# A gated linear attention with two MLPs: reads and state products with 48 columns of weights in place of 64

## The chip, the cores and the metric

The program runs on one core of a Trainium2 chip. The metric is the time of one execution on the device in microseconds. Lower is better.

## The reference

A gated linear attention (4 batches, 8 heads, 768 tokens, 48 values a head) is followed by two MLPs over its 3072 tokens.

```python
batch, n_heads, seq, head_dim = (4, 8, 768, 48)
for t in range(S):
    cur = np.einsum('bhd,bhe->bhde', u[None] * kt, vt)
    y[:, :, t] = np.einsum('bhd,bhde->bhe', rt, state + cur)
    state = wt[:, :, :, None] * state + np.einsum('bhd,bhe->bhde', kt, vt)
x = y.transpose(0, 2, 1, 3).reshape(B * S, H * D)
h = x @ w_in                          # 384 -> 2048
x = (h * clip(h + 3, 0, 6) / 6) @ w_out   # 2048 -> 384
out = ((x @ w1) * (x @ w2) @ w3) @ w_out2   # 384 -> 1024 -> 1024 -> 384
```

## The kernel before, in words

**The attention** is cut into 24 chunks of 128 tokens (6 a batch), numbered g, and 12 groups of two chunks, numbered p. Eight heads make four pairs (a). In SBUF and PSUM a pair's first head takes rows 0 to 47 and its second head rows 64 to 111 (`D` = 48, `HB` = 64, `HP` = 112). Within a chunk the matrix A (which token reads which, with the decays between them) is built in five levels; a level is a set of products of r and k (line 1097) whose result VectorE or ScalarE copies into the tile `A_own`, and before each level VectorE scales k and r by decays (line 791). After the levels come three more steps of a group: `TURN` (k is transposed, line 1112), `READ_A` (chunk 2p is read, then both chunks' state products) and `READ_B` (chunk 2p+1 is read).

**A read** (`read`, line 1133) has for each pair and head one matmul with v as the weights and A as the moving operand: y of 128 tokens goes to `ps_att`, which the profile names `ps_acc`. Where the chunk takes a state from the one before (20 of 24), eight more matmuls with the state as weights add r times the state (line 1141). **A state product** (`new_states`, line 1155) has turned k as weights and v as the moving operand. The last chunk of a batch leaves no state, so four groups of twelve have 8 such matmuls and eight have 16. Every matmul of float32 shows as two records in the profile.

In lines 1133 and 1155 each head's weights have 64 columns: 48 of its own and 16 that follow in `v_sb` or `k_turned` (for the last head a pad of zeros). So rows 48 to 63 and 112 to 127 of the result are written as well. Line 1141 and line 1097 have no more columns than their result needs. Nothing downstream uses rows 48 to 63 of y: `y_copy` (ScalarE) copies rows 0 to 111 of `ps_att`, and the DMAs of `move_x` take each head's 48 rows out of `y_sb`. `update` (VectorE, line 908) adds rows 0 to 111 of the state products to the decayed state, and line 1141 reads each head's 48 rows of it.

**The first MLP** runs in 96 slots beside the attention. In slot n TensorE has the attention step of that slot, then `project(n - 1)` (18 matmuls, `ps_acc<-g_hi,w_out_hi` and its kin, lines 1061 to 1063), then `hidden(n + 2)` (18 matmuls, `ps_h`). ScalarE and VectorE turn `ps_h` into `gated`, `g_hi` and `g_lo` between them. Group p's eight steps take eight slots, twelve slots ahead of the MLP's count: the first group and part of the second are done before slot 0, while weights are loaded. The last read is in slot 83. **The second MLP** follows with nothing of the attention beside it (w3 times w_out2 is formed once at the start, line 1220). The order on each engine is written out by hand, and engines wait for each other by semaphores.

Of the kernel before, what the change touches and what calls it, by code (L numbers as in the profile page):

```python
# [11 lines left out]
B, H, S, D = 4, 8, 768, 48  # L12
# [4 lines left out]
HB = 64  # L17
HP = HB + D
C = 128
# [20 lines left out]
TURN, READ_A, READ_B = LEVELS, LEVELS + 1, LEVELS + 2  # L40
# [32 lines left out]
def updates(g):  # L73

    return g + 1 - (g + 1) // CB


def leaves_state(g):
    return g % CB != CB - 1


def takes_state(g):
    return g % CB != 0
# [14 lines left out]
def gated_linear_attention_two_mlps(nc, rT, kT, wT, r, k, v, w, u, w_in, w_out, w1, w2, w3T, w_out2,  # L98
# [3 lines left out]
    with ctx:  # L102
        cursor = [0]

        def sb(name, shape, dt=F32):
            size = 1 if dt == U8 else 4
            for n in shape[1:]:
                size *= n
            t = at(name, shape, dt, cursor[0])
            cursor[0] += (size + 31) // 32 * 32  # L110
            assert base + cursor[0] <= nc.sbuf_usable_end, (name, cursor[0])
            return t
# [37 lines left out]
        A_own = sb("A_own", [P, 2, 2, PAIRS, C])  # L150
        v_sb = sb("v_sb", [P, 2 * DM + V_PAD])
        k_turned = sb("k_turned", [P, 2, K_TURNED])
# [39 lines left out]
        ps_att = ps_acc[:, KT, :]  # L192
# [80 lines left out]
        def flat(x):  # L273
            return x[:].rearrange("d a t -> d (a t)")
# [19 lines left out]
        def banks_of(p, step):  # L294

            if p == 1 and step in (1, 3):
                return ps_acc[:, 0:2, :]
            if p > 0 or step == 1:
                return ps_lv[:]
            return ps_acc[:, 2:4, :] if step in (2, 4) else ps_acc[:, 0:2, :]  # L300
# [758 lines left out]
        def _(pe):  # L1059
# [5 lines left out]
            def cols_of(p, c, a):  # L1065
                return slice(a * GT + c * C, a * GT + (c + 1) * C)
# [50 lines left out]
            def read(g):  # L1117

                p, c = divmod(g, 2)
                if c == 0:  # L1120
                    pe.wait_ge(v_loaded, 16 * (p + 1))
                if g == 0:
                    pe.wait_ge(zeroed, 2)
                if p == 0:
                    pe.wait_ge(a_started, g + 1)
                if g > 0:
                    pe.wait_ge(y_out, g)
                if takes_state(g):
                    pe.wait_ge(state_new, updates(g - 1))
                for a in range(PAIRS):  # L1130
                    for h in range(2):
                        first = c * DM + (2 * a + h) * D
                        last = nc.tensor.matmul(  # L1133
                            ps_att[h * HB:(h + 1) * HB, a * C:(a + 1) * C],
                            v_sb[:, first:first + HB], A_own[:, h, c, a, :],
                            start=(a == 0), stop=not takes_state(g), skip_group_check=True)
                if takes_state(g):
                    for a in range(PAIRS):
                        for h in range(2):
                            rows = slice(h * HB, h * HB + D)  # L1140
                            last = nc.tensor.matmul(  # L1141
                                ps_att[rows, a * C:(a + 1) * C], state[g % 2][rows, a, :],
                                flat(r_sb[p % 2])[rows, cols_of(p, c, a)],
                                start=False, stop=True, skip_group_check=True)
                last.then_inc(y_done, 1)

            def new_states(p):
                for c in range(2):
                    g = 2 * p + c
                    if leaves_state(g):  # L1150
                        pe.wait_ge(k_turns_out, updates(g))
                        for a in range(PAIRS):
                            for h in range(2):
                                first, at_col = c * DM + (2 * a + h) * D, a * HP + h * HB
                                last = nc.tensor.matmul(
                                    banks_of(p, READ_A)[h * HB:(h + 1) * HB, c, a * D:(a + 1) * D],
                                    k_turned[:, c, at_col:at_col + HB], v_sb[:, first:first + D],
                                    start=(a == 0), stop=True, skip_group_check=True)
                        last.then_inc(state_products, 1)

            def attention(p, step):
                if step < LEVELS:
                    level_products(p, step)
                elif step == TURN:
                    turn(p)
                elif step == READ_A:
                    read(2 * p)
                    new_states(p)
                else:
                    read(2 * p + 1)  # L1170
# [193 lines left out]
```

## Time and profile before

| | |
|---|---|
| median of 3 runs | 935.88 us (934.26 to 936.74) |
| the profiled execution | 930.96 us |
| its span, first to last instruction | 929.2 us |
| TensorE busy | 905.5 us, 97% |
| weight loads of TensorE busy | 815.5 us, 88% |
| VectorE busy | 554.9 us, 60% |
| ScalarE, GpSimd busy | 314.3 us, 268.9 us |
| granted TensorE clock, mean | 0.993 |

The span is what the trace shows of the profiled execution; 1.8 us of its time lie outside. "Busy" for TensorE is the union of the matmul records, whose ends overlap the next record's start, so spacing of starts, not the duration of one, tells what a matmul costs in a row of them.

### The profile page before, as it was taken

The numbers are of one execution on the slowest core, as the hardware profiler recorded it, in microseconds if no ns is written. First come the engines' busy times: TensorE is split into PE (matmuls) and PEld (weight loads), VectorE is DVE, ScalarE is ACT, GpSimd is POOL, SyncE is SP. The second block draws the span as 40 slices with busy tenths as digits, with TensorE's granted clock in tenths as the row PEclk, the third lists the DMA queues.
The fourth block names the chain that finished last, engine by engine and source line by source line (L and its number), as shares of the span: only waits on it lengthen the run. The fifth ranks groups of instructions, "written<-read, shape, count | busy, mean of one in ns | idle before, by whom it ended". The sixth has DMA issues, their size and how long they took to land.

```text
span 929.2 us, 22908 instructions
## 1 busy us (share of the span) xinstructions
PE 905.5 (97%) x9992; PEld 815.5 (88%) x9992; DVE 554.9 (60%) x746; ACT 314.3 (34%) x508; POOL 268.9 (29%) x209
## 2 busy tenths in 40 slices
PE   8898989999999999999999999999999999999998
PEld 4566889999999999989999999998888888888887
DVE  5888996878687888787888753552222221322221
ACT  0324433343433343333334343543122222222212
POOL 0665736363536363636363600000000000000000
PEclk9989999999999999999999999999999999999999
DMA  9996524343434444334344101531020202000000
GB/s 299 339 287 210 151 71 144 95 147 106 133 95 126 122 125 117 117 105 128 109 123 118 40 21 35 167 123 52 1 68 1 68 1 68 1 35 1 5 30 34
DMA packets 62482, 93.29 MB, mean 100 GB/s; under 512 B 7927, under 2 KB 48462, under 8 KB 62382
## 3 DMA queue, kind: packets, MB, share of 16 engines
q1 hardware_dynamic: 59390, 88.16, 31.5%
q10 hardware_dynamic: 2992, 3.67, 1.3%
q8 instruction: 78, 1.28, 0.6%
q14 instruction: 22, 0.18, 0.1%
HBM read 76.07 MB, written 11.01 MB: 94 GB/s over the span
## 4 chain that ended last, share of the span: by engine, by line
PE 78%; DVE 12%; POOL 2%; DMA 2%; issue 2%; SPq 1%; ACT 1%; DVEq 0%; POOLq 0%
PE ps_acc L1061 11%; PE ps_acc L1062 9%; PE ps_acc L1063 9%; PE ps_h L1063 9%; PE ps_h L1062 9%; PE ps_h L1061 9%; PE ps_lv L1062 4%; PE ps_lv L1063 4%; PE ps_lv L1061 4%; PE ps_lv L1097 3%; DVE k_sb L791 2%; DVE r_sb L791 2%; PE ps_acc L1133 2%; PE ps_acc L1141 2%; DVE A_own L882 2%
## 5 line engine op out<-in xcount | busy, mean ns | idle before, releaser
L527 POOL TENSOR_TENSOR tok_a<-tok_a 128x384 f32<-128x384 f32 x126 | 169.2, 1369 | 208.7 <-DMA tok_a<-in_k 208.7
L570 ACT ACTIVATE g_hi<-gated 128x512 fp32r<-128x512 f32 x144 | 91.0, 632 | 248.6 <-PE ps_acc L1063 124.5
L1061 PE MATMUL ps_acc<-g_hi,w_out_hi 128*128 128x256 f32 x576 | 170.2, 296 | 0.0
L1061 PE MATMUL ps_h<-x_hi,w_in_hi 128*128 128x256 f32 x576 | 162.8, 283 | 3.1 <-ACT w_out L570 3.1
L1062 PE MATMUL ps_h<-x_hi,w_in_lo 128*128 128x256 f32 x576 | 162.7, 283 | 0.0
L1063 PE MATMUL ps_h<-x_lo,w_in_hi 128*128 128x256 f32 x576 | 162.6, 282 | 0.0
L1062 PE MATMUL ps_acc<-g_hi,w_out_lo 128*128 128x256 f32 x576 | 162.0, 281 | 0.0
L1063 PE MATMUL ps_acc<-g_lo,w_out_hi 128*128 128x256 f32 x576 | 161.4, 280 | 0.0
L1043 DVE TENSOR_TENSOR gated<-gated,ps_lv 128x512 f32<-128x512 f32 x48 | 33.0, 688 | 188.5 <-PE ps_lv L1063 188.5
L1061 PEld LDWEIGHTS ps_acc<-g_hi,w_out_hi 128*128 128x128 f32 x576 | 108.3, 188 | 5.2 <-issue 2.0
L968 DVE TENSOR_TENSOR g_lo<-gated,g_hi 128x512 fp32r<-128x512 f32 x96 | 76.8, 800 | 59.9 <-ACT g_hi L570 59.9
L1061 PEld LDWEIGHTS ps_h<-x_hi,w_in_hi 128*128 128x128 f32 x576 | 109.3, 190 | 3.5 <-ACT w_out L570 3.3
L1062 PEld LDWEIGHTS ps_h<-x_hi,w_in_lo 128*128 128x128 f32 x576 | 109.3, 190 | 0.1
L1063 PEld LDWEIGHTS ps_h<-x_lo,w_in_hi 128*128 128x128 f32 x576 | 109.3, 190 | 0.0
L1063 PEld LDWEIGHTS ps_acc<-g_lo,w_out_hi 128*128 128x128 f32 x576 | 108.6, 189 | 0.0
L1062 PEld LDWEIGHTS ps_acc<-g_hi,w_out_lo 128*128 128x128 f32 x576 | 108.4, 188 | 0.0
L671 ACT ACTIVATE gated<-ps_h,three 128x512 f32<-128x512 f32 x96 | 66.0, 687 | 114.9 <-PE ps_h L1063 114.4
L960 DVE SCALAR_TENSOR_TENSOR gated<-gated,ps_h 128x512 f32<-128x512 f32 x96 | 65.4, 681 | 48.5 <-ACT gated L671 48.4
L791 DVE TENSOR_TENSOR r_sb<-r_sb,totals 112x512 f32<-112x512 f32 x72 | 67.2, 934 | 0.0
L791 DVE TENSOR_TENSOR k_sb<-k_sb,totals 112x512 f32<-112x512 f32 x72 | 66.5, 923 | 0.0
L570 ACT ACTIVATE gated<-ps_h 128x512 f32<-128x512 f32 x48 | 28.7, 598 | 111.6 <-PE ps_h L1063 111.6
L1097 PEld LDWEIGHTS ps_lv<-r_sb,k_sb 48*32 48x32 f32 (+3 forms) x3456 | 47.5, 121 | 19.8 <-issue 12.3
(94 smaller groups left out, 1607.8 us busy)
## 6 DMA issues: line engine op xcount, KB each, us to landing
tok_a<-in_r SPq DMA_DIRECT2D x21, 768.0 KB, 4.2
tok_a<-in_w SPq DMA_DIRECT2D x21, 384.0 KB, 4.8
v_sb<-in_v SPq DMA_DIRECT2D x12, 384.0 KB, 3.8
x_scratch<-x_out SPq DMA_DIRECT2D x12, 384.0 KB, 4.3
x_in<-x_scratch SPq DMA_DIRECT2D x6, 768.0 KB, 6.1
tok_a<-in_k SPq DMA_DIRECT2D x22, 192.0 KB, 5.0
out<-x_out SPq DMA_DIRECT2D x5, 768.0 KB, 4.0
x_sb<-y_sb SPq DMA_DIRECT2D x138, 24.0 KB, 2.3
```

The source lines that it names most:

```text
L527: return nc.gpsimd.tensor_tensor(dst, x, y, ALU.mult)
L570: return nc.scalar.activation(dst, src, ACT.Copy, **scale)
L671: nc.scalar.activation(gated[n % 2][:], ps_h[n % 2][:], ACT.Relu, bias=three[:]).then_inc(relu_done, 1)
L791: return nc.vector.tensor_tensor(dst, x, y, ALU.mult)
L882: nc.vector.copy_predicated(halves(A_own[0:rows].rearrange("s h c a t -> s (h c a t)"), size)[:, :, 1, :], lmask[0:rows, step, :, :].rearr ...
L960: nc.vector.scalar_tensor_tensor(out=gated[n % 2][:], in0=gated[n % 2][:], scalar=6.0, in1=ps_h[n % 2][:], op0=ALU.min, op1=ALU.mult).then ...
L968: nc.vector.tensor_tensor(g_lo[n % 2][:], gated[n % 2][:], g_hi[n % 2][:].bitcast(F32), ALU.subtract).then_inc(g_lo_done, 1)
L1043: nc.vector.tensor_tensor(gated[n % 2][:], gated[n % 2][:], ps_lv[:, n % 2, :], ALU.mult).then_inc(ab_made, 1)
L1061: nc.tensor.matmul(psum, hi, moving_hi, start=start, stop=False)
L1062: nc.tensor.matmul(psum, lo, moving_hi, start=False, stop=False)
L1063: return nc.tensor.matmul(psum, hi, moving_lo, start=False, stop=stop)
L1097: last = nc.tensor.matmul(psum[s0 + i:s0 + i + count, h, at_col:at_col + span // 2] .rearrange("s (n l) -> s n l", l=size), k_g[rows, s + ...
```

## The change

The weights of the reads under A and of the state products are 48 columns wide, and the results 48 rows high. The count of instructions, their order, the waits, the moving operands and all other lines stay.

```diff
@@ read(g)
                     for h in range(2):
                         first = c * DM + (2 * a + h) * D
                         last = nc.tensor.matmul(
-                            ps_att[h * HB:(h + 1) * HB, a * C:(a + 1) * C],
-                            v_sb[:, first:first + HB], A_own[:, h, c, a, :],
+                            ps_att[h * HB:h * HB + D, a * C:(a + 1) * C],
+                            v_sb[:, first:first + D], A_own[:, h, c, a, :],
                             start=(a == 0), stop=not takes_state(g), skip_group_check=True)
@@ new_states(p)
                                 first, at_col = c * DM + (2 * a + h) * D, a * HP + h * HB
                                 last = nc.tensor.matmul(
-                                    banks_of(p, READ_A)[h * HB:(h + 1) * HB, c, a * D:(a + 1) * D],
-                                    k_turned[:, c, at_col:at_col + HB], v_sb[:, first:first + D],
+                                    banks_of(p, READ_A)[h * HB:h * HB + D, c, a * D:(a + 1) * D],
+                                    k_turned[:, c, at_col:at_col + D], v_sb[:, first:first + D],
                                     start=(a == 0), stop=True, skip_group_check=True)
```

On TensorE's queue nothing moves. From the first read to level 0 of group 1 the rows of before are these (weight columns x moving columns, and how many in a row):

```order
L1133 MATMUL ps_acc<-A_own,v_sb 64x128 x8
L1155 MATMUL ps_acc<-v_sb,k_turned 64x48 x16
L1220 MATMUL ps_h<-w_out_sb,w3T_sb_108 128x384 x4
L1133 MATMUL ps_acc<-A_own,v_sb 64x128 x8
L1141 MATMUL ps_acc<-r_sb_69,state_80 48x128 x8
L1097 MATMUL ps_lv<-r_sb_70,k_sb_72 60x32 x32
```

and those of the change at the same place:

```order
L1133 MATMUL ps_acc<-A_own,v_sb 48x128 x8
L1155 MATMUL ps_acc<-v_sb,k_turned 48x48 x16
L1220 MATMUL ps_h<-w_out_sb,w3T_sb_108 128x384 x4
L1133 MATMUL ps_acc<-A_own,v_sb 48x128 x8
L1141 MATMUL ps_acc<-r_sb_69,state_80 48x128 x8
L1097 MATMUL ps_lv<-r_sb_70,k_sb_72 60x32 x32
```

Only the first number of lines 1133 and 1155 differs, here and at every later read.

## Rows read from the trace of the kernel before

**Rows 1.** Page: busy time, share of span, instructions; granted clock by slices

```profile
PE 905.5 (97%) x9992; PEld 815.5 (88%) x9992; DVE 554.9 (60%) x746; ACT 314.3 (34%) x508; POOL 268.9 (29%) x209
PEclk9989999999999999999999999999999999999999
```

**Rows 2.** Busy time in three stretches: stretch, length, busy by engine, clock, DMA

```profile
0.00:130.00 130.00, 115.72 (x1422) 83.72 (x1423) 109.01 (x139) 41.52 (x68) 70.06 (x54) 0.95 0.78 241
130.00:575.00 445.00, 438.73 (x6714) 420.37 (x6714) 342.81 (x473) 169.91 (x280) 198.84 (x155) 1.00 0.36 105
575.00:929.00 354.00, 351.05 (x1860) 311.42 (x1858) 103.09 (x135) 102.84 (x161) 0.00 (x0) 1.00 0.14 43
```

**Rows 3.** Chain that ended last, 148 to 174 us: start, us, what

```profile
148.35 1.02 PE ps_acc L1133 x16
...
150.38 0.60 PE ps_lv L1155 x16
...
161.97 0.70 ACT gated L671
...
173.60 0.92 PE ps_lv L1097 x63
```

**Rows 4.** The same chain, 100 to 109 us

```profile
100.49 0.94 DVE w_out_lo L941
...
106.71 1.45 DVE r_sb L791
```

**Rows 5.** Timeline of DVE, 160 to 163 us, with idle before and its releaser

```profile
160.56 0.69 DVE L968 TENSOR_TENSOR g_lo<-gated,g_hi 128x512 fp32r<-128x512 f32 x1 [2.31 <-ACT g_hi L570]
162.69 0.69 DVE L960 SCALAR_TENSOR_TENSOR gated<-gated,ps_h 128x512 f32<-128x512 f32 x1 [1.44 <-ACT gated L671]
```

**Rows 6.** Instructions of lines 1133, 1141, 1155 from 130 us on: durations min/median/max

```profile
L1133 PEld LDWEIGHTS ps_acc<-A_own,v_sb x320: 132/137/138, 148.3 to 569.8; 128*64 128x64 f32 x160
L1141 PEld LDWEIGHTS ps_acc<-r_sb,state x272: 116/120/121, 149.3 to 570.8; 48*48 48x48 f32 x136
L1155 PEld LDWEIGHTS ps_lv<-v_sb,k_turned x256: 132/138/139, 150.3 to 564.4; 128*64 128x64 f32 x128
```

**Rows 7.** Timeline of PE at two reads: start, us, line, weights, moving, count

```profile
148.28 1.09 PE L1133 MATMUL ps_acc<-A_own,v_sb 128*64 128x128 f32 x16
149.30 1.08 PE L1141 MATMUL ps_acc<-r_sb,state 48*48 48x128 f32 x16
150.31 0.67 PE L1155 MATMUL ps_lv<-v_sb,k_turned 128*64 128x48 f32 x16
150.91 0.39 PE L1061 MATMUL ps_acc<-g_hi,w_out_hi 128*128 128x256 f32 x1
...
242.16 1.14 PE L1155 MATMUL ps_lv<-v_sb,k_turned 128*64 128x48 f32 x32
243.23 0.39 PE L1061 MATMUL ps_acc<-g_hi,w_out_hi 128*128 128x256 f32 x1
```

**Rows 8.** Timeline of PE, the last pair of the read at 148.28

```profile
149.09 0.28 PE L1133 MATMUL ps_acc<-A_own,v_sb 128*64 128x128 f32 x2
```

**Rows 9.** Timeline of PE, three levels of group 3, each with what follows

```profile
161.86 1.08 PE L1097 MATMUL ps_lv<-r_sb,k_sb 48*60 48x32 f32 x64
162.87 0.39 PE L1061 MATMUL ps_acc<-g_hi,w_out_hi 128*128 128x256 f32 x1
...
173.60 0.92 PE L1097 MATMUL ps_lv<-r_sb,k_sb 48*48 48x32 f32 x64 [0.79 <-DVE A_own L882]
174.45 0.38 PE L1061 MATMUL ps_acc<-g_hi,w_out_hi 128*128 128x256 f32 x1
...
184.04 1.10 PE L1097 MATMUL ps_lv<-r_sb,k_sb 48*32 48x64 f32 x64
185.07 0.39 PE L1061 MATMUL ps_acc<-g_hi,w_out_hi 128*128 128x256 f32 x1
```

**Rows 10.** Waits of PE, longest in total first

```profile
PE ps_lv L1097 <- DVE A_own L882: 9.0, 10, 2.0
```

## The prediction

> **What bounds the kernel now.** I read the page first, for which engine is full, and then busy time by stretch. TensorE is busy 97% of the span and VectorE 60% [rows 1]. The stretches show that TensorE is not the bound everywhere: up to 130 us it is busy 115.72 of 130.00 us and VectorE 109.01; from 130 to 575 us, where slots of the first MLP and attention steps alternate, TensorE has 438.73 of 445.00; behind that the attention is over [rows 2]. So a saving on TensorE counts in the middle stretch, and what is changed lies there and in the first one only.
>
> The chain of work that ended last must confirm that the changed lines themselves are on the path, since a share of busy time doesn't. In the middle stretch it does: the read of line 1133, the state products of line 1155 and the MLP's matmuls follow each other on the chain without a gap, down to the `gated` of ScalarE at 161.97 us, which waits for TensorE's `ps_h`; then the chain runs over VectorE until line 1097 at 173.60 us [rows 3]. In the first stretch, at the reads around 99 and 107 us, the chain holds VectorE's work alone, line after line [rows 4]; a faster TensorE only waits longer there.
>
> One thing could swallow the gain in the middle: TensorE waits for VectorE's `A_own` in ten places, 9.0 us in all [rows 10], and if VectorE's work ahead of such a place didn't start earlier, the wait would only grow. The timeline of VectorE shows that it does start from TensorE: ahead of `g_lo` at 160.56 us it was idle for 2.31 us, and ahead of `gated` at 162.69 us for 1.44 us, released by ScalarE's copy of TensorE's result [rows 5]. A saving per group of a few tenths of a us moves all of that forward. It fits into that idle time many times over.
>
> **The change, part by part.** It removes 16 of 64 weight columns in each matmul of lines 1133 and 1155. It adds and moves nothing: no wait, DMA or instruction, so no other queue has anything new ahead of it. From 130 us on it touches 320 records of line 1133 (20 reads of 16) and 256 of line 1155 (128 pairs) [rows 6]. The two heads of a pair run side by side, so I count by pairs of records. Between 130 us and the end, line 1155 stands in four runs of 16 records (the batches' last groups) and six of 32.
>
> *Does a load of 48 columns cost less?* Line 1141 is the nearest row: its 48-column load takes 120 ns where the 64-column load of line 1133 takes 137 and that of line 1155 138 [rows 6]. Whether this shows in the time depends on what a pair waits for, its load or its moving columns.
>
> *The reads, line 1133.* A run of 16 records at 64 columns starts at 148.28 us and the next begins at 149.30: 1.02 us. The run of line 1141 behind it has 48 columns, as many records and the same 128 moving columns, and takes from 149.30 to 150.31: 1.01 us [rows 7]. So the 128 moving columns set the pace, and the load of the next pair lies under them; only the first load of a run has no cover. It is 137 - 120 = 17 ns shorter [rows 6], which is what is left of the difference of 0.01 to 0.02 us. I take 17 ns a read: 20 x 0.017 = 0.34 us. From below it could be 0.01 a read (0.2 us), from above 0.02 (0.4 us).
>
> *The state products, line 1155.* Here a pair moves only 48 columns, and the load should be what it waits for. A run of 32 records, 16 pairs, takes 242.16 to 243.23 = 1.07 us, a run of 16 records 150.31 to 150.91 = 0.60 us [rows 7]: (1.07 - 0.60) / 8 = 59 ns a pair. What it is at 48 columns is read off line 1097, which has 16 groups of four records in a run (two heads by two halves of the chunk, side by side), 32 moving columns in each, and weights of various width. With 60 columns it takes 161.86 to 162.87 = 1.01 us, with 48 columns 173.60 to 174.45 = 0.85 us [rows 9]. That is 0.16 us for 12 columns and 16 groups: 0.83 ns a column. The law carries over: 4 more columns would make 1.01 + 16 x 4 x 0.00083 = 1.06 us, and line 1155 with 64 columns and 16 pairs takes 1.07. So a pair with 48 columns saves 16 x 0.83 = 13.3 ns, if nothing else binds first. The moving columns could: with 64 of them over 32 columns of weights a run takes 184.04 to 185.07 = 1.03 us [rows 9], a little under what 64 columns of weights would. So 48 moving columns bind no earlier than 48 columns of weights, at 0.85 us a run. I take 13.3 ns a pair, 128 x 0.0133 = 1.70 us. Bounds: nothing (the pair has a floor of its own; the weights of line 1155 fill 128 rows and those of line 1097 only 48) and, by the difference of the loads themselves, 17 to 18 ns a pair, 2.3 us.
>
> Four records of line 1097 with 32 moving columns go by in 0.85 / 16 = 53 ns at 48 weight columns and in 63 at 60, the run's tail included, so they show no floor between the two [rows 9].
> The Trainium skill has a rule that speaks against the change here: TensorEngine Tiling, section Instruction Overhead, says that each matmul carries about 60 cycles, so that one with a single moving column takes as long as one with 60. By it, and the 2.4 GHz of the page TensorE: Matmul & The Clock Gate, a pair of two passes would stop at 50 ns (an estimate), the gain of a pair at 9 ns, and the sum at 0.34 + 128 x 0.009 = 1.5 us in place of 2.04.
>
> *Where the gain is hidden.* In the first stretch lie the other four reads and two runs of line 1155 with 32 records. At the rates above they would save 4 x 0.017 + 32 x 0.0133 = 0.49 us, but VectorE's work covers it [rows 4], and I count nothing of it. Were that cover gone, it would come on top.
>
> *Rows that are no longer written.* Rows 48 to 63 of `ps_att` and of the state products keep what stood there. ScalarE's copy and VectorE's sum are as long as before. I count nothing.
>
> **The sum.** 0.34 + 1.70 = 2.04 us, 0.22% of the profiled execution, whose span of 929.2 us becomes 927.2 and whose time of 930.96 becomes 928.9. The runs shown have a median of 935.88, 0.5% over that execution; the saving is the same few instructions in each, so I forecast 935.88 - 2.04 = 933.8 us. What a measurement of this kernel can tell from no change is about 0.3%, 2.8 us, and the runs of before alone lie 2.5 us apart. The saving is probably real and probably not seen.
>
> **Rivals.**
>
> *Nothing is gained.* Either line 1155 has a floor that has nothing to do with its weights, or the saving comes back as wait for `A_own`. For the floor speaks that no row has 48 columns with all 128 rows of weights; against it that line 1155 lies on the line drawn through the other widths. For the waits speak the 9.0 us [rows 10]; against them VectorE's idle time behind TensorE [rows 5]. Only the first loads remain at most: 935.5 to 935.9 us.
>
> *A floor part of the way.* The pairs of line 1155 fall from 59 ns but stop short of the line drawn through line 1097, whose four records use four corners of the array while those of line 1155 use all rows. Halfway, 6 to 7 ns a pair, the gain is 128 x 0.0065 + 0.34 = 1.2 us: 934.7 us. For and against it stands what was said of the floor; the rule on overhead of TensorEngine Tiling in the Trainium skill is of this kind.
>
> *More is gained.* The load of line 1155 falls by its full 17 ns a pair, and the first stretch gives its share too: 2.3 + 0.34 + 0.5 = 3.1 us, 932.8 us, 0.34%. The chain in the first stretch speaks against the second half of it.
>
> *The two heads no longer run side by side.* This is the case that ends slower. The two heads of line 1133 share all 128 rows and are kept apart by columns alone: 0 to 63 and 64 to 127. If the pairing depends on each filling its half, at 48 columns one would wait for the other. Seven intervals of pairs take 148.28 to 149.09 = 0.81 us [rows 7, 8], 0.116 a pair; one after the other, each pair would take that much again, 160 x 0.11 = 18 us for the reads, and line 1155 would pay two loads of some 45 ns in place of one pair at 59, 128 x 0.032 = 4 us. Less 2 us saved: 935.9 + 20 = 956 us. It decides from 2.04 / 160 = 13 ns a pair of reads on. Against it: line 1141, 48 columns wide, keeps the pace of line 1133 [rows 7], so it is paired; but its heads also lie in rows of their own, so it can't exclude this.
> The Trainium skill bears on it: TensorEngine Tiling, section Tiling Modes, has column tiles of 32, 64 and 128 only, so that 48 columns would be at home in a tile of 64 as before. No row here shows it for weights with all 128 rows.
>
> **Chances.** The likeliest, a gain of 1.6 to 2.8 us: 0.58. A floor part of the way: 0.11. Nothing gained: 0.18. More gained: 0.08. Pairs lost: 0.03, and 0.02 for something else that costs. The time is that of the likeliest, 933.8. The range takes the likeliest, the floor and most of nothing and more, and a spread of the median of some 1 us on either side: 931.9 to 936.6. The true change is within 0.3% in nearly all of the first three cases, but a median that lies 1 us off would put some of the first beyond it: faster by over 0.3% 0.20, within 0.3% 0.73, slower by over 0.3% 0.07.
>
> **What would show it.** In the profile of the changed kernel a load of lines 1133 and 1155 takes 120 ns; a run of line 1155 with 32 records takes 0.85 us to the next start, one with 16 records 0.49; a run of line 1133 still takes 1.01; VectorE's idle time ahead of `gated` and TensorE's waits for `A_own` stay. The forecast is wrong if a run of line 1155 stays at 1.07 (floor), if the waits of line 1097 grow by what the runs lose (swallowed), or if a run of line 1133 goes to some 1.9 us (pairs lost).

## The result and the profile after

| | before | changed |
|---|---|---|
| median, 20 runs each | 933.59 us (930.36 to 937.54) | 931.12 us (928.16 to 934.66) |
| ratio, 95% interval | | 0.9967 (0.9955 to 0.998) |
| profiled execution's span | 929.2 us | 929.4 us |
| TensorE busy in it | 905.5 us | 903.2 us |

By the ratio over all runs the changed kernel is 0.33% faster: 3.1 us, between 1.9 and 4.2; its median is 2.5 us lower. The time lies 0.8 us below the range that was given (931.9 to 936.6), and the change just past the 0.3% that I had thought could not be told. The median of before has moved too: the three runs shown first had 935.88, all twenty have 933.59.

The two profiled spans don't show the gain; the changed kernel's is even 0.2 us longer. So I read the places, not the total. First the instructions of lines 1155 and 1133 from 130 us on in the changed kernel (durations in ns, min/median/max), which answer to [rows 6]:

```profile
L1155 PEld LDWEIGHTS ps_lv<-v_sb,k_turned x256: 119/125/125, 152.2 to 564.7; 128*48 128x48 f32 x128
L1133 PEld LDWEIGHTS ps_acc<-A_own,v_sb x320: 119/123/123, 150.2 to 570.0; 128*48 128x48 f32 x160
```

The loads fell from 138 and 137 ns to 125 and 123, so by 13 to 14 ns, not by the 17 or 18 by which line 1141 is shorter; that line's loads have fewer rows as well. Then TensorE's timeline at the same two groups as in [rows 7]:

```profile
150.16 1.08 PE L1133 MATMUL ps_acc<-A_own,v_sb 128*48 128x128 f32 x16
151.17 1.08 PE L1141 MATMUL ps_acc<-r_sb,state 48*48 48x128 f32 x16
152.17 0.56 PE L1155 MATMUL ps_lv<-v_sb,k_turned 128*48 128x48 f32 x16
152.67 0.39 PE L1061 MATMUL ps_acc<-g_hi,w_out_hi 128*128 128x256 f32 x1
...
243.68 0.92 PE L1155 MATMUL ps_lv<-v_sb,k_turned 128*48 128x48 f32 x32
244.53 0.39 PE L1061 MATMUL ps_acc<-g_hi,w_out_hi 128*128 128x256 f32 x1
```

From start to start, a run of reads takes 1.01 us (before 1.02), a run of 16 state-product records 0.50 (0.60) and one of 32 records 0.85 (1.07). These are the 1.01, 0.49 and 0.85 that were forecast. From 130 us on that makes 20 x 0.013 = 0.26 us for the reads and 128 pairs x 13 ns = 1.66 us for the state products, 1.9 us together.

Where the span lost them again is seen in the chain. In both kernels it holds every read from 148 us on. Of before, the starts of the reads of groups 2 to 4:

```profile
155.43 1.02 PE ps_acc L1133 x16
194.63 1.02 PE ps_acc L1133 x16
201.03 1.02 PE ps_acc L1133 x16
...
240.20 1.02 PE ps_acc L1133 x16
247.75 1.02 PE ps_acc L1133 x16
```

and of the changed kernel:

```profile
150.22 1.01 PE ps_acc L1133 x16
157.19 1.01 PE ps_acc L1133 x16
196.37 1.01 PE ps_acc L1133 x16
202.55 1.01 PE ps_acc L1133 x16
...
241.73 1.01 PE ps_acc L1133 x16
249.06 1.01 PE ps_acc L1133 x16
```

Within a group, from `READ_A` to `READ_B`, 7.08 us became 6.97 (with the 148.35 of [rows 3]), 6.40 became 6.18 and 7.55 became 7.33: 0.11 for a run of 16 records, 0.22 for one of 32, kept in full. But the first read of group 2 comes at 150.22 in place of 148.35, 1.9 us later, before one of the changed instructions of the middle stretch has run. And between groups, from `READ_B` to the next `READ_A`, nothing changes (39.20 and 39.17 us before, 39.18 both times after); other intervals of the same kind scatter from 37.9 to 39.6 in both. From this read to the last one, at 569.09 us before and 569.33 after by the timelines, the changed kernel needs 1.6 us less. TensorE's wait for `A_own` from 130 us on is 6.6 us in place of 6.3: the gain has not turned into waits. One execution against another differs in the first stretch by as much as the change is worth.

### The profile page after: what moved, and what is told of

Its sections match the earlier page's. It is cut to its first block, busy times and chain, and to the rows that moved or that the text cites. A ratio compares the mean times of both kernels' runs of the same rounds, so it can differ in the third digit from the quotient of the medians.

```text
span 929.4 us, 22908 instructions
## 1 busy us (share of the span) xinstructions
PE 903.2 (97%) x9992; PEld 812.7 (87%) x9992; DVE 557.8 (60%) x746; ACT 314.5 (34%) x508; POOL 265.4 (29%) x209
## 4 chain that ended last, share of the span: by engine, by line
PE 80%; DVE 12%; issue 2%; DMA 2%; POOL 1%; ACT 1%; SPq 1%; DVEq 0%
PE ps_acc L1061 11%; PE ps_acc L1062 10%; PE ps_acc L1063 10%; PE ps_h L1063 9%; PE ps_h L1062 9%; PE ps_h L1061 9%; PE ps_lv L1097 4%; PE ps_lv L1063 4%; PE ps_lv L1062 4%; PE ps_lv L1061 4%; DVE k_sb L791 2%; PE ps_acc L1133 2%; DVE r_sb L791 2%; PE ps_acc L1141 2%; PE ps_h L1220 2%
## 5 line engine op out<-in xcount | busy, mean ns | idle before, releaser
L527 POOL TENSOR_TENSOR tok_a<-tok_a 128x384 f32<-128x384 f32 x126 | 166.6, 1348 | 212.1 <-DMA tok_a<-in_k 212.1
L1097 PE MATMUL ps_lv<-r_sb,k_sb 48*56 48x32 f32 (+4 forms) x3456 | 53.9, 212 | 13.1 <-DVE A_own L882 9.4
```

Source lines behind the costliest of these rows:

```text
L527: return nc.gpsimd.tensor_tensor(dst, x, y, ALU.mult)
L1097: last = nc.tensor.matmul(psum[s0 + i:s0 + i + count, h, at_col:at_col + span // 2] .rearrange("s (n l) -> s n l", l=size), k_g[rows, s + ...
```

## The experiments

The diffs are against the kernel before unless it is said otherwise. "Before" in each comparison is the kernel before, run beside them.

### The change and its parts

**again** is the changed kernel. **reads_only** has the diff's first hunk alone, **states_only** the second alone. **early_only** has both, but with the width chosen by group:

```diff
+                wide = D if p < 2 else HB
-                            v_sb[:, first:first + HB], A_own[:, h, c, a, :],
+                            v_sb[:, first:first + wide], A_own[:, h, c, a, :],
...  (the rows of the result, and line 1155, in the same way)
```

Expected:

> The change once more, unaltered, on another chip. Theory A (the change is worth what its instructions save from 130 us on, 1.9 us, and the 3.1 us of the first comparison is that plus scatter): ratio 0.998, 0.997 to 0.999. Theory B (it is worth more, the first stretch or something else gives another 1 us): ratio 0.9967 again. In the profile both expect state products in 0.84 us a run of 32 records.

> Only the reads (line 1133) have 48 columns; the state products keep 64. Theory A: 20 reads save 13 ns each, 0.3 us, ratio 0.9997, not to be told from 1. Theory B: if the reads hold the unexplained part (an earlier copy of y, for one), ratio 0.999 or less. Profile: run of line 1133 1.01 us, run of line 1155 with 32 records 1.04 to 1.07 as before.

> Only the state products (line 1155) have 48 columns. Theory A: 128 pairs save 13 ns each, 1.7 us, ratio 0.9982. Theory B: the ratio of the whole change or of none. Profile: run of line 1155 with 32 records 0.84 us, run of line 1133 1.02.

> Both are 48 columns wide in groups 0 and 1 alone (the four reads and two runs of state products before 130 us), and 64 from group 2 on. Theory A: VectorE's chain covers them, ratio 1.000. Theory B: the first stretch gives the missing 0.5 to 1 us, ratio 0.9990 to 0.9995, and the chain of that stretch shows line 1155 or 1133 on it.

Measured, 12 runs each (before 934.99 us):

| | median us | ratio | 95% interval |
|---|---|---|---|
| again | 930.26 | 0.9960 | 0.9939 to 0.9982 |
| reads_only | 934.22 | 0.9998 | 0.9981 to 1.0015 |
| states_only | 930.48 | 0.9960 | 0.9942 to 0.9978 |
| early_only | 934.42 | 0.9997 | 0.9981 to 1.0014 |

The state products carry the gain and the reads next to nothing, as the sum had it. But two of the ratios are 0.9960, not the 0.9980 of the instructions. Theory B, that 48 columns are worth 3 us or more, was not out. reads_only's profile shows how large an accident can be. Two reads of its chain, the end of one group and the start of the next:

```profile
341.85 1.01 PE ps_acc L1133 x16
...
383.34 1.01 PE ps_acc L1133 x16
```

41.49 us for an interval that took 37.9 to 39.6 in the profiles of before and after. No change of width is that large. What happened in it is seen in TensorE's timeline and in the busy time of two stretches (the granted clock is the third number from the end):

```profile
360.78 0.92 PE L1097 MATMUL ps_lv<-r_sb,k_sb 48*48 48x32 f32 x64 [1.57 <-DVE A_own L882]
```

```profile
358.00:361.90 3.90, 2.33 (x77) 2.11 (x76) 3.90 (x6) 0.83 (x2) 0.94 (x1) 1.00 0.63 131
361.90:365.50 3.60, 3.60 (x19) 3.60 (x19) 1.70 (x4) 1.36 (x4) 0.00 (x0) 0.53 0.02 5
```

TensorE waits 1.57 us for `A_own` (0.85 us at the same place in the kernel before). Right behind it the granted clock falls to about half, 1.2 in place of 2.4 GHz, and the MLP's matmuls start 0.21 us apart in place of 0.12. Against the same interval of before, 39.24 us, the longer wait makes 0.7 us and the clock 1.5. Three more intervals of this kind, two in early_only (41.49 and 41.11 us) and one in rep5_48 below (41.51), show the same fall behind a wait of 1.58 us. A wait as long without a fall occurs too (1.6 us in the kernel before), so what decides it stays open. The runs agree that the clock counts: of the 35 runs of the kernel before beside this set, the five with a mean granted clock of 0.987 took 936.8 us on the mean and the five with 0.994 or more 931.9.

### The same with GpSimd's work taken away

What else scatters? VectorE's operations of one shape come in two durations. In the timeline of VectorE in the kernel before, a multiplication of k and one of r take 1.5 us each while GpSimd multiplies without a pause (four operations in 5.59 us):

```profile
151.71 1.50 DVE L791 TENSOR_TENSOR k_sb<-k_sb,totals 112x512 f32<-112x512 f32 x1
153.13 1.53 DVE L791 TENSOR_TENSOR r_sb<-r_sb,totals 112x512 f32<-112x512 f32 x1
```

```profile
147.07 5.59 POOL L527 TENSOR_TENSOR tok_a<-tok_a 128x384 f32<-128x384 f32 x4
152.62 2.95 POOL L527 TENSOR_TENSOR A_own<-corner,bmask 128x512 f32<-128x512 f32 x2
```

and at 163.49 and 164.09 us, with GpSimd idle, 0.69 and 0.68. **quiet_64** and **quiet_48** do GpSimd's products by token on 16 of 384 columns, so that these products are left out for the rest and y is another; quiet_48 also has the change.

```diff
-                k_s, w1_s, w2_s = tok[:, K_TOK, :], tok[:, W_TOK, :], tok[:, W_TOK + 1, :]
+                k_s, w1_s, w2_s = tok[:, K_TOK, 0:FEW], tok[:, W_TOK, 0:FEW], tok[:, W_TOK + 1, 0:FEW]
-                times(tok[:, 1, :], tok[:, 1, :], k_s)
+                times(tok[:, 1, 0:FEW], tok[:, 1, 0:FEW], k_s)
...  (the other products by token in the same way; FEW = 16)
```

> 64 columns as before, and GpSimd's products by token done on 16 of 384 columns (the other columns of those products are left out, so y is another). Theory A' (what scatters the runs, and the gain beyond 1.9 us with it, is where GpSimd's work meets VectorE's): VectorE's operations of 1.4 to 1.5 us fall to 0.6 to 0.7, TensorE's wait for A_own goes, a group costs the same time in every execution, and the runs spread less than the 7 us of before. Rival: the scatter stays, it is from the start (DMA) alone.

> The same with 48 columns in the reads and state products (again with the products by token on 16 of 384 columns alone). Theory A': against quiet_64 exactly the instructions' saving from 130 us on, 1.9 us, and up to 0.5 us of the first stretch: ratios 0.0020 to 0.0026 apart. Theory B (48 columns are worth 3 us or more by themselves): 0.0033 or more apart.

Measured, 4 runs each: quiet_64 909.51 us (909.07 to 909.92), quiet_48 907.09 us (906.68 to 908.04). The scatter of 7 us is down to 0.9 and 1.4; as a standard deviation, which does not grow with the count of runs, it is 0.4 and 0.7 where the eleven runs of the kernel before beside them have 2.2. The change is worth 2.4 us, uncertain by nearly 1 us with four runs a side. Of VectorE's groups by line, first the kernel before from 130 us on, then quiet_64, where lines are one higher:

```profile
L791 DVE TENSOR_TENSOR r_sb<-r_sb,totals 112x512 f32<-112x512 f32 x57 | 52.1, 915 | 0.0
```

```profile
L792 DVE TENSOR_TENSOR r_sb<-r_sb,totals 112x512 f32<-112x512 f32 x54 | 37.0, 686 | 0.0
```

The first 130 us of quiet_64, to be read against the first line of [rows 2]:

```profile
0.00:130.00 130.00, 125.05 (x1657) 93.59 (x1658) 97.31 (x158) 48.56 (x79) 21.24 (x56) 1.00 0.81 252
```

The chain of quiet_64 at reads from 130 us on:

```profile
133.68 1.02 PE ps_acc L1134 x16
140.77 1.02 PE ps_acc L1134 x16
179.10 1.02 PE ps_acc L1134 x16
...
547.78 1.02 PE ps_acc L1134 x16
```

and in the chain of quiet_48:

```profile
132.72 1.01 PE ps_acc L1134 x16
139.70 1.01 PE ps_acc L1134 x16
178.02 1.01 PE ps_acc L1134 x16
...
544.91 1.01 PE ps_acc L1134 x16
```

The r multiplication takes 686 ns on the mean in place of 915. The granted clock is another difference: 1.00 in the first 130 us in place of 0.95, and no fall behind them. So these kernels are nearly without both sources of scatter, and don't tell how much each of the two makes. From `READ_B` to the next `READ_A` both kernels take 38.33 and 38.32 us. From the first of these reads to the last it is 414.10 us against 412.19: 1.91 us, the instructions' 1.9. The other 0.5 of the 2.4 us is the first stretch's, as much as its own instructions would give (4 x 0.013 + 32 x 0.0133 = 0.48); in the two profiles it is 0.96 us (133.68 and 132.72), so the first stretch still scatters by some tenths of a us. In the middle stretch theory A' held: the change gives what its instructions give and nothing beyond. The full kernel remained to be asked.

### State products five times over

**rep5_64** and **rep5_48** repeat the state products, the second at 48 columns (reads at 64 in both):

```diff
-                        for a in range(PAIRS):
+                        for a in 5 * list(range(PAIRS)):
```

> Each state product is done five times over at 64 columns (the same result). From 130 us on 128 pairs become 640: 512 more at 58 ns, 29.9 us, ratio about 1.032, and up to 7.5 us more for the 128 extra pairs of the first stretch if VectorE doesn't cover them.

> Each state product five times over at 48 columns, the reads at 64. Theory A (a pair saves 13.3 ns and nothing else follows): 640 pairs save 8.5 us against rep5_64, and up to 10.6 us if the first stretch is no longer covered; ratios 0.009 to 0.0115 apart. Theory B (a gain that is not by the pair but comes once): 10.5 us or more, beyond what the profile's own pairs give from 130 us on. Pairs start 45 ns apart, against 58.

Measured, 6 runs each: 967.78 us, ratio 1.0356 (1.0325 to 1.0386), and 963.51 us, ratio 1.0299 (1.0266 to 1.0332). The medians are 4.3 us apart, the means 5.8, with an uncertainty of some 3.7 us at this scatter: below the 8.5 us of theory A, which is not excluded, and below the 10.5 of theory B, which is. TensorE's timeline shows that the pairs did what they should. In rep5_64:

```profile
205.11 4.82 PE L1155 MATMUL ps_lv<-v_sb,k_turned 128*64 128x48 f32 x160
209.86 0.39 PE L1061 MATMUL ps_acc<-g_hi,w_out_hi 128*128 128x256 f32 x1
```

and in rep5_48:

```profile
205.31 3.77 PE L1155 MATMUL ps_lv<-v_sb,k_turned 128*48 128x48 f32 x160
209.01 0.39 PE L1061 MATMUL ps_acc<-g_hi,w_out_hi 128*128 128x256 f32 x1
```

That is 4.75 against 3.70 us for 80 pairs, 13.1 ns a pair. In seven of the ten groups from 130 us on the gain is kept: `READ_A` to `READ_B` takes 10.23 in place of 11.30 us, or 8.42 in place of 8.96. In the three others, whose state products follow the reads under A directly, most of it is lost: here the next read comes 9.76 us after the one before in place of 10.12, a gain of 0.36 where 1.05 was saved. The chain of rep5_48 has a gap there of a kind that the other kernels lack:

```profile
209.08 0.32 PE ps_acc L1061
...
210.22 0.43 issue
210.65 0.39 PE ps_acc L1063
```

"issue" is time in which TensorE waited for nothing that the profile shows. Behind 160 records at 22 ns each it stood still for 0.43 us among the MLP's matmuls; rep5_64 has no such piece there. It explains most of that group's loss. I take it for its instructions coming too slowly, but nothing here tests that. From the read of group 2 to the last, 6.6 us are kept of the 8.5 that the instructions save; the three groups lose 1.8 us. So this pair confirms the price of a pair, and not the total.

### What binds a pair at 48 columns

Both are against the changed kernel. **states_40** has 40 columns of weights (8 of a head's 48 rows of the state are left out), **states_moving64** 64 moving columns:

```diff
-                                    k_turned[:, c, at_col:at_col + D], v_sb[:, first:first + D],
+                                    k_turned[:, c, at_col:at_col + 40], v_sb[:, first:first + D],
```

```diff
-                                    banks_of(p, READ_A)[h * HB:h * HB + D, c, a * D:(a + 1) * D],
-                                    k_turned[:, c, at_col:at_col + D], v_sb[:, first:first + D],
-                                    start=(a == 0), stop=True, skip_group_check=True)
+                                    banks_of(p, READ_A)[h * HB:h * HB + D, c, a * D:a * D + HB],
+                                    k_turned[:, c, at_col:at_col + D], v_sb[:, first:first + HB],
+                                    start=True, stop=True, skip_group_check=True)
```

> The change with 40 columns of weights in the state products (8 of a head's 48 rows of the state are left out). It asks what binds a pair at 48: if weights still did, a pair would fall by another 6.7 ns to 38 and a run of 32 records to 0.73 us; if the 48 moving columns take over close by, it stops at 42 to 43 ns, 0.80 us.

> The change with 64 moving columns in the state products (each block's last 16 columns are written over by the next, the result is the same). If moving columns cost what weight columns do, a pair goes back to 55 to 58 ns and a run of 32 records to 1.0 us, the whole gain being lost; if weights bind alone, it stays at 45 ns and 0.84 us.

One run each, 931.11 and 934.08 us, which at this scatter tell nothing; the spacing of the records does. TensorE's timeline in states_40 and then in states_moving64:

```profile
243.73 0.88 PE L1155 MATMUL ps_lv<-v_sb,k_turned 128*40 128x48 f32 x32
244.54 0.39 PE L1061 MATMUL ps_acc<-g_hi,w_out_hi 128*128 128x256 f32 x1
```

```profile
245.36 1.10 PE L1155 MATMUL ps_lv<-v_sb,k_turned 128*48 128x64 f32 x32
246.39 0.39 PE L1061 MATMUL ps_acc<-g_hi,w_out_hi 128*128 128x256 f32 x1
```

0.81 us with 40 columns of weights, where weights alone would have made 0.73 to 0.75, and 1.03 with 64 moving columns, nearly the 1.07 of before. So a pair takes what the longer of its loads and its moving columns takes, a moving column costs about what a weight column does, and the change stopped just short of where the moving columns take over. Eight weight columns fewer give only 0.04 us in a run of 32 records.

### The comparison itself, the change once more, and from group 2 on

**control** is the kernel before, **again2** the changed one, **late_only** early_only turned round (`wide = HB if p < 2 else D`).

> The kernel before, unaltered, compared with itself. It measures the comparison: ratio 1.000, and if scatter alone makes 1 to 2 us of difference, it may come out anywhere from 0.998 to 1.002. Theory B (the change is worth 3 us) wants it within 0.001 of 1.

> The change a third time. Theory A (1.9 to 2.4 us): ratio 0.9975 to 0.998. Theory B (3 us and over): 0.9967 or less.

> 48 columns from group 2 on, 64 in groups 0 and 1. Theory A: 1.9 us, ratio 0.998. If the first stretch carries part of the gain in the full kernel, this lies 0.0005 or more above the whole change; if it is Theory B with its source in the middle stretch, 0.9967.

| 12 runs each, before 934.58 us | median us | ratio | 95% interval |
|---|---|---|---|
| control | 933.82 | 0.9989 | 0.9974 to 1.0003 |
| again2 | 931.21 | 0.9965 | 0.9952 to 0.9979 |
| late_only | 931.54 | 0.9966 | 0.9951 to 0.9981 |

The kernel before comes out 0.8 us faster than itself. Against the control, the change is worth 2.6 us and its part from group 2 on 2.3. But the control is only twelve runs, and against the kernel before again2 and late_only stand at 0.9965 and 0.9966, which is what theory B had forecast. By the means of the runs, those of the control counted with the kernel before, the three comparisons of the whole change give 2.8, 3.8 and 2.8 us; together, weighted by their scatter, 3.0 us with a 95% interval of 2.3 to 3.7. So in the full program the change is worth more than the 1.9 us of its instructions from 130 us on, and their sum with the first stretch, 2.4, lies at the lower end. What the rest of some 0.6 us is stays open. The mean clock explains half of it at most: 0.9917 over 44 runs of the changed kernel and 0.9912 over 102 of the kernel before, and over all these runs a thousandth goes with some 0.6 us. Whether the change makes falls of the clock from 135 us on rarer is not shown: there are three in the four profiles with 64-column state products done once, none in the eight with 48 or 40 columns, and one in rep5_48.

Whether the 0.5 us of the first stretch count in the full kernel stays open: 931.54 against 931.21 and early_only's 0.9997 can't tell it.

### A faster version: the state products ahead of the read

In the changed kernel's timeline above, 32 state-product records between line 1141 and the MLP lie between two changes in how the array is used: 128 rows, 48 rows, 128 rows. **states_first** puts them ahead of the read, where the step from one to the other keeps rows and columns as they are (against the changed kernel):

```diff
                 elif step == READ_A:
-                    read(2 * p)
+                    pe.wait_ge(v_loaded, 16 * (p + 1))
+                    if p == 0:
+                        pe.wait_ge(zeroed, 2)
                     new_states(p)
+                    read(2 * p)
```

**quiet_first** is the same on quiet_48.

> The change, and the state products ahead of the read in READ_A. Lines 1155 and 1133 both have 128 rows and one head's columns in each half of the array; line 1141 has 48 rows. In the changed kernel the step from 1133 to 1141 takes 0.20 us from last start to first and so does that from 1141 to 1155, while from 1133 to 1155 it takes 0.10. With 1155 ahead the second step of 0.20 becomes one of about 0.10 or less: 0.1 us for each of the seven groups from 130 us on that take a state into READ_A and some 0.04 for the others, about 0.8 us, ratio some 0.9990 of the changed kernel. Rival: no gain, because the drain at the end of the read (0.20 against 0.14 us behind the state products) takes it back.

> As quiet_48 (products by token on 16 of 384 columns alone), and the state products ahead of the read. In the profile of states_first the step from the state products to the read took 0.04 us, where the steps into and out of the state products took 0.20 and 0.14 before. Against quiet_48's 907.1 us: 0.08 to 0.1 us for each of ten groups from 130 us on, 0.9 us less, 906.2 us. Rival (the order costs what it saves, since the read and the copy of y come later): 907.1.

Measured: states_first 929.33 us in 10 runs, ratio 0.9947 (0.9928 to 0.9966), before 933.86. quiet_first 906.24 us (905.9 to 906.36, 4 runs) against quiet_48's 907.09: 0.85 us, where 0.9 was expected. So the order is worth 0.85 us where it can be measured. In the profiles it comes from the seven groups whose `READ_A` takes a state, about 0.14 us each; the three others, whose state products followed the read of line 1133 directly before, gain nothing. states_first, by its median the fastest kernel that does the whole work, is faster than before beyond doubt; that it beats the changed kernel in the full program lies within the scatter. TensorE's timeline in states_first:

```profile
238.65 0.92 PE L1155 MATMUL ps_lv<-v_sb,k_turned 128*48 128x48 f32 x32
239.40 1.05 PE L1133 MATMUL ps_acc<-A_own,v_sb 128*48 128x128 f32 x16
240.38 1.08 PE L1141 MATMUL ps_acc<-r_sb,state 48*48 48x128 f32 x16
241.38 0.39 PE L1061 MATMUL ps_acc<-g_hi,w_out_hi 128*128 128x256 f32 x1
```

The state products take 0.75 us to the start of the read in place of 0.85, and the read of line 1133 0.98 in place of 1.01.

## Why the prediction was wrong

**The level and its spread: this step failed.** "The runs shown have a median of 935.88 ... so I forecast 935.88 - 2.04 = 933.8", with "a spread of the median of some 1 us on either side". Three runs don't fix the level of this kernel. Twenty runs of it lie between 930.36 and 937.54 with a median of 933.59, 2.3 us lower, so that the baseline was off by more than the 2.04 us that was forecast for the change. With 933.59 the same sum gives 931.55, and 931.12 was measured. The signs were there: the profiled execution had 930.96, 4.9 us under that median, and I noted it and set it aside; that execution belongs to the same kernel and lies well inside what twenty runs show. A range for a time must hold the scatter of the level beside that of the change.

**What makes the scatter** was not in the prediction, which took all but the changed instructions as the same in each execution. At least two things make it differ. VectorE's two-input operations take up to 1.5 us in place of 0.7, depending on when they meet GpSimd's. And TensorE's granted clock falls to half for a short while, mostly in the first stretch (0.95 on the mean there) and in some executions once more behind a long wait for `A_own`, at 1.5 us a fall. With GpSimd's products cut down both are nearly gone, and intervals of one kind agree to 0.01 us.

**The size of the saving is short of what was measured.** The sum has 2.04 us; the three comparisons together give 3.0 (2.3 to 3.7). The two terms of the sum came out nearly as forecast, so what is missing, 0.3 us at the least, is neither of them. The first stretch, which the prediction put at nothing, would give 0.5 us of it if it counts; the cause of the rest stays open. The rival "More is gained" has the size, 3.1 us, but not the reasons: its 17 ns a pair did not come, and its 0.5 us of the first stretch could not be told in the full program.

**The price of a pair was right**: 13.3 ns forecast, 13 measured, from another line of the kernel at other shapes. The upper bound, 17 to 18 ns, was not reached. The floor of its own and the floor part of the way did not appear; pairs stand at 3.70 us for 80, 46 ns with the tail, under the 50 ns that I had worked out from the 60 cycles of the Trainium skill (TensorEngine Tiling, Instruction Overhead).

**The reads were slightly too dear**: 17 ns a read taken, 13 measured (1.02 to 1.01 us), 0.26 us in place of 0.34.

**The gain is not swallowed** by waits for `A_own`: right (6.3 and 6.6 us, and 1.91 us kept of 1.92 in the quiet pair). **The first stretch counts for nothing**: not shown. With GpSimd's products cut down it counted for 0.5 us by the medians and 0.96 in the profiles; with them it could not be measured.

**Nothing ends slower; the heads stay side by side**: right. The run of reads is at 1.01 us, not at 1.9.

**"Probably real and probably not seen"** fell on the wrong side, narrowly: twenty runs each saw 0.33% with an interval of 0.25%. By the quiet pair and by the control the whole change is worth 2.4 to 2.6 us, 0.26% to 0.28%, by the three comparisons together 0.32% (0.25% to 0.40%). On which side of 0.3% it lies is not settled.

## What to carry to other kernels

In a row of small matmuls each costs the longer of its weight load and its moving columns, and a level of the same kernel with other widths gives both prices; cutting the shorter of the two gains only at the first load of a run. Before a difference of 0.3% is predicted or explained, the scatter of the kernel before must be known, and the kernel compared with itself shows what the comparison can tell. Read the granted clock of the place where an interval is long before another cause is sought. A variant that takes away the source of the scatter, even one that leaves work out, measures a small change far better than more runs do, but it measures it in that variant: here it gave 2.4 us where the full program had 3.0 (2.3 to 3.7).

## What the runs showed of the hardware that I had not expected

**GpSimd beside VectorE.** Cutting GpSimd's products to 16 of 384 columns took 25 us off the program (934.38 to 909.51 us); TensorE's waits for `A_own` are gone with them, and the granted clock in the first 130 us is 1.00 in place of 0.95. VectorE's r multiplication by totals fell from 915 to 686 ns.
The Trainium skill, page SBUF — State Buffer, section "SBUF: two separate sides", says that a VectorE operation with two SBUF inputs and a GpSimd operation that reads SBUF lock each other out of a shared pair of ports for a whole instruction. The durations agree, 0.68 or 1.5 us for the same shape; what part of the 25 us is this, what part the shorter work of GpSimd itself and what part TensorE's clock was not separated.

**Changing how the array is cut.** From the last start of a run to the first of the next takes about 0.20 us where the rows of the weights change from 128 to 48 or back, and as much from a read of 48 columns to the MLP's matmuls of 128, with 128 rows in both (three groups of states_first). From state products to read, with 128 rows and 48 columns in both, it takes 0.04 us, where from state products to the MLP it took 0.14.
The Trainium skill, page TensorEngine Tiling, section Key Properties, says that a change of tiling mode drains the array and a change of tile does not. The 0.85 us that quiet_first gained agree.

**Standing still for nothing shown.** Behind 160 records at 22 ns each came a pause within the MLP's matmuls in three groups (0.43, 0.42 and 0.25 us), where these records followed the reads under A directly; behind line 1141 came none in three others, and at 29 ns each none anywhere. What causes it stays open.

**A falling clock in the middle of dense work.** In reads_only TensorE's granted clock was 0.53 from 361.9 to 365.5 us, behind a wait of 1.57 us, and matmuls started 0.21 us apart in place of 0.12.
